# Attention with cluster masks: value products in two blocks a head, row maxima two to a key tile, cluster work a head sooner

### What is the reference?

```python
def _attn_ref(q, k, v, centroids):
    q_assign = np.argmax(np.einsum('bhsd,hcd->bhsc', q_n, c_n), axis=-1)   # 16 clusters
    k_assign = np.argmax(np.einsum('bhsd,hcd->bhsc', k_n, c_n), axis=-1)
    mask = q_assign[:, :, :, None] == k_assign[:, :, None, :]
    scores = scale * np.matmul(q, k.transpose(0, 1, 3, 2))
    scores = np.where(mask, scores, -1000000000.0)
    scores = scores - np.max(scores, axis=-1, keepdims=True)
    attn = np.exp(scores)
    attn = attn / (np.sum(attn, axis=-1, keepdims=True) + 1e-09)
    return np.matmul(attn, v)
```

### What does the change do?

- `ps_max` swaps its two banks; the turned maxima go to 256 columns of bank 3 and 512 of bank 7, and are copied in two parts.
- Value products of a head come in two blocks of three key tiles (after key tile 3, and after key tile 0 of the next head) and no longer in three of two.
- The products for the maxima of a head come two to a key tile: 0 to 3 in key tiles 4 and 5 of the head two before, 4 to 11 in key tiles 0 to 3 of the head before.
- Cluster products stand at key tile 0, and the chain behind them moves with them: `below_max` ahead of the even head's last add, `ranked` and `below_first` around the odd head's first add, `first_max` behind maximum 8, `one_hot` at key tile 3, `turn_rows` at the odd head's end.
- ScalarE rounds a pair's inputs in bunches of three and two, the last one a head later.
- The first head's one-hot rows are picked by 12 products with the identity, and copied from PSUM by VectorE and ScalarE; before, they were turned by VectorE and placed by eight transfers. Of 17 products that only keep TensorE running, 6 are left.

```diff
-        F_TURNED, F_BELOW, F_BELOW_FIRST, F_ROWS = (1, 4), (3, 9), (7, 13), (10, 14)
+        F_TURNED, F_BELOW, F_BELOW_FIRST, F_ROWS = (1, 4), (3, 9), (7, 12), 13
@@ gpsimd
             for h in range(FIRST, BH - 1):
+                if h == -1:
+                    below_max(1)
                 if h % 2 == 1 and pairs and G > 0:
-                    below_max(G)
+                    ranked(G)
                 if live(h):
                     add(h, 1)
                 if h % 2 == 1 and pairs and G > 0:
-                    ranked(G)
+                    below_first(G)
...
-                if h % 2 == 1 and pairs and G > 0:
-                    below_first(G)
                 if live(h):
                     add(h, 4)
+                if h % 2 == 0 and 2 <= (h + 4) // 2 < NPAIR and h >= 0:
+                    below_max((h + 4) // 2)
@@ scalar, copy_m
-                s.activation(q2[h // 2 % 2][0:1, h % 2, :].rearrange("o (e q) -> o e q", e=2), ps_m,
-                             ACT.Copy).then_inc(m_copied, 1)
+                for e in range(2):
+                    s.activation(q2[h // 2 % 2][0:1, h % 2, ROW * e:S if e else ROW], ps_m[e],
+                                 ACT.Copy).then_inc(m_copied, 1)
@@ scalar
-            place_key_rows(0)
+            act.wait_ge(first_picked, 2)
+            for half in range(2):
+                s.activation(first_rows_of(k1, half), picked(4 + half), ACT.Copy).then_inc(first_copied, 1)
...
-                        for n in {0: (0,), 1: (1, 2), 2: (3,), 3: (4,), 5: (5,)}.get(kt, ()):
+                        for n in {0: (0, 1, 2), 3: (3, 4)}.get(kt, ()):
                             round_heads(G, n)
...
-                    if odd and kt == 5:
-                        one_hot(G)
+                    if odd and h > 0 and kt == 3:
+                        one_hot(G)
+                    if kt == 3 and live(h + 1):
+                        copy_m(h + 1)
@@ vector
-                for w in range(2, U):
+                for w in range(4, U):
                     if live(h + 1):
                         take_max(h + 1, w)
-                    if rows and w == 4:
-                        turn_rows(GR)
-                    if odd and GO > 1 and w == 4:
-                        cluster_max(GO)
+                    if h % 2 == 0 and 2 < (h + 4) // 2 < NPAIR and w == 5:
+                        cluster_max((h + 4) // 2)
+                    if odd and h > 0 and w == 8:
+                        first_max(GO)
                 if live(h + 1):
                     join_max(h + 1)
-                if odd:
-                    first_max(GO)
...
                 if live(h - 1):
                     finish(h - 1)
+                if odd and h > 0:
+                    turn_rows(GO)
                 if live(h + 2):
-                    take_max(h + 2, 0)
-                    take_max(h + 2, 1)
+                    for w in range(4):
+                        take_max(h + 2, w)
@@ tensor
+            def pick_first_rows():
+                pe.wait_ge(first_act, F_HOT[0])
+                for bank, c in ((2, 0), (4, NCL)):
+                    for j in range(JT):
+                        at = C2 * j + c
+                        last = t.matmul(psum[0:D + NCL, bank + j // 3, P * (j % 3):P * (j % 3) + P],
+                                        hot_all[:, at:at + D + NCL], ident_r[:], start=True, stop=True)
+                    last.then_inc(first_picked, 1)
+            MAX_AT = ((4, 5), (6, 7), (8, 9), (10, 11), (0, 1), (2, 3))
...
+                if live(h):
+                    scores(h, kt, 0)
+                for w in some[:1]:
+                    maxima(of, w)
+                if live(h):
+                    scores(h, kt, 1)
+                for w in some[1:]:
+                    maxima(of, w)
+                if kt == 0 and live(h - 1):
+                    if h % 2 == 0 and (h + 4) // 2 < NPAIR:
                         cluster((h + 4) // 2)
+                    for j in range(3, KT):
+                        pv(h - 1, j)
...
+                if kt == 3 and live(h):
+                    if live(h - 1):
+                        denominators(h - 1)
+                    for j in range(3):
+                        pv(h, j)
+                if kt == 3 and live(h + 1):
+                    turn_m(h + 1)
```

More of the change, by code:

```diff
@@ L60, in attention_and_mlps @@
         psum = ctx.enter_context(nc.psum_tensor("psum", [P, 8, 512], F32))
-        ps_max = [psum[:, 3 + i, 0:HALF] for i in range(NM)]
-        ps_m = psum[0:1, 3:5, 0:HALF]
+        ps_max = [psum[:, 4 - i, 0:HALF] for i in range(NM)]
+        ROW = 2 * P
+        ps_m = [psum[0:1, 3, 0:ROW], psum[0:1, 7, 0:S - ROW]]
         ps_cluster = psum[:, 7, 0:2 * TG]
@@ L85, in attention_and_mlps @@
             sq = [sb_early(f"sq{i}", [P, G_TOK]) for i in range(2)]
-            cl_t, cl_d, cl_s, cl_w, hot = (sb_early(n, [P, 2, JT, C2]) for n in ("cl_t", "cl_d", "cl_s", "cl_w", "hot"))
+            cl_t, cl_d, cl_s, cl_w = (sb_early(n, [P, 2, JT, C2]) for n in ("cl_t", "cl_d", "cl_s", "cl_w"))
+            hot_all = sb_early("hot_all", [P, D + 2 * JT * C2], F32R)
             rows_t = sb_early("rows_t", [P, 2, TG])
+        hot = hot_all[:, D:].rearrange("p (h j c) -> p h j c", h=2, j=JT)
         p_all = [arena[:, S * i:S * i + S] for i in range(NP_)]
@@ L98, in attention_and_mlps @@
             "t1_hi", "t1_lo", "t2_hi", "t2_lo", "t3_hi"))
-        cl_end = sb("cl_end", [P, 2 * JT * C2 * 6 - 4 * G_TOK])
+        cl_end = sb("cl_end", [P, 2 * JT * C2 * 6 + D - 4 * G_TOK])
         cen, cen_sq, cen_n = sb("cen", [P, 2 * D]), sb("cen_sq", [P, D]), sb("cen_n", [P, 4])
@@ L128, in attention_and_mlps @@
         placed_first, still_set = sems("placed_first", 2), sem("still_set")
-        F_TURNED, F_BELOW, F_BELOW_FIRST, F_ROWS = (1, 4), (3, 9), (7, 13), (10, 14)
+        F_TURNED, F_BELOW, F_BELOW_FIRST, F_ROWS = (1, 4), (3, 9), (7, 12), 13
+        first_picked, first_copied = sem("first_picked"), sem("first_copied")
         F_SIGN, F_HOT = (1, 4), (3, 6)
@@ L310, in attention_and_mlps, with picked, first_rows_of @@
         y_act, y_dve = sem("y_act"), sem("y_dve")
+        def picked(bank):
+            return psum[D:D + NCL, bank, 0:HALF].rearrange("c (j g t) -> c j g t", j=JT // 2, g=NG)
+        def first_rows_of(t, half):
+            return t[0][D:D + NCL, 0, :].rearrange("c (g j t) -> c j g t", g=NG, j=JT)[
+                :, JT // 2 * half:JT // 2 * half + JT // 2]
         def later(j):
@@ L327, in p_of @@
             return p_all[(KT * h + kt) % NP_]
-        N_CONST, N_CONST_DVE = 7, 3
+        N_CONST, N_CONST_DVE = 7, 4
         block = ctx.enter_context(nc.Block())
@@ L358, in place_first_pair, with place_second_head @@
                 sp.dma_start(k1[0][0:D, 0].bitcast(F32), k2[0][D:P, 0].bitcast(F32)).then_inc(placed_first[0], DMA)
[L359 to L363, removed]
+            def place_second_head():
+                sp.wait_ge(first_dve, F_ROWS)
+                for g in range(NG):
+                    sp.dma_start(q1[0][D:D + NCL, 1, TG * g:TG * g + TG].bitcast(F32),
+                                 rows_t[32 * g:32 * g + NCL, 1]).then_inc(placed_first[1], DMA)
             def place_first(G):
@@ L418, in _ @@
                     place_second(G)
+                    if G == 0:
+                        place_last(0)
+                        place_second_head()
                 if h == BH - 2:
@@ L427, in _ @@
                     place_x(h - 1)
-                if h % 2 == 0 and 0 <= G < NPAIR:
+                if h % 2 == 0 and 0 < G < NPAIR:
                     place_last(G)
@@ L735, in first_hot, with place_key_rows @@
                              scale=BIG).then_inc(first_act, 1)
-            def place_key_rows(i):
-                act.wait_ge(first_dve, F_ROWS[i])
+            def place_key_rows():
+                act.wait_ge(first_dve, F_ROWS)
                 for g in range(NG):
-                    act.dma_start(k1[0][D:D + NCL, i, TG * g:TG * g + TG].bitcast(F32),
-                                  rows_t[32 * g + NCL:32 * g + 2 * NCL, i]).then_inc(placed_first[i], DMA)
+                    act.dma_start(k1[0][D:D + NCL, 1, TG * g:TG * g + TG].bitcast(F32),
+                                  rows_t[32 * g + NCL:32 * g + 2 * NCL, 1]).then_inc(placed_first[1], DMA)
             round_heads(0, 0)
@@ L755, in _ @@
             round_heads(0, 5)
-            place_key_rows(1)
+            place_key_rows()
             for h in range(FIRST, BH):
@@ L767, in _ @@
                     if even:
-                        for n in {0: (0,), 1: (1, 2), 2: (3,), 3: (4,), 5: (5,)}.get(kt, ()):
+                        for n in {0: (0, 1, 2), 3: (3, 4)}.get(kt, ()):
                             round_heads(G, n)
-                    if kt == 4 and live(h + 1):
-                        copy_m(h + 1)
-                    if odd and kt == 5:
-                        one_hot(G)
[L774 to L777, removed]
```

(130 more changed lines are left out.)

### What does the profiler show before the change?

How to read it: one execution, slowest core, us unless ns; L and a number is a source line. 1 busy time by engine, 2 the same in 40 slices (tenths; PEclk the granted TensorE clock), 3 DMA queues, 4 the chain that set the end, 5 groups by cost and what they waited for, 6 DMA issues and landing times. The chain is left out here.

```text
span 772.9 us, 10945 instructions
## 1 busy us (share of the span) xinstructions
PE 756.5 (98%) x3677; PEld 584.5 (76%) x3677; DVE 586.1 (76%) x918; ACT 382.5 (49%) x628; POOL 206.1 (27%) x151
## 2 busy tenths in 40 slices
PE   6899999999999999999999999999999999999998
PEld 4666666665657888888888888888888878888886
DVE  6587768776768554567888999999888898888644
ACT  5566766677574222344444443332356463353543
POOL 4589999999970100200000000000000000000000
PEclk9999999999999999999999999999999999999999
DMA  4434434442404323133223222121224112201242
GB/s 154 116 99 117 118 99 129 118 114 62 144 17 151 115 81 109 55 109 102 88 82 109 69 82 82 41 82 53 71 83 123 54 53 72 82 27 42 96 149 96
DMA packets 35921, 70.48 MB, mean 91 GB/s; under 512 B 6120, under 2 KB 10216, under 8 KB 35872
## 3 DMA queue, kind: packets, MB, share of 16 engines
q1 hardware_dynamic: 35248, 69.05, 28.8%
q10 hardware_dynamic: 624, 0.82, 0.3%
HBM read 52.50 MB, written 3.15 MB: 72 GB/s over the span
## 5 line engine op out<-in xcount | busy, mean ns | idle before, releaser
L1060 DVE TENSOR_REDUCE m_half<-psum 128x1 f32<-128x384 f32 x192 | 104.4, 557 | 51.7 <-PE psum L1616 51.0
L581 POOL TENSOR_TENSOR arena<-arena 128x768 f32<-128x768 f32 x75 | 137.3, 1831 | 19.9 <-ACT arena L660 15.8
L660 ACT ACTIVATE arena<-psum 128x384 f32<-128x384 f32 x192 | 87.6, 486 | 58.8 <-PE psum L1593 56.6
L1616 PE MATMUL psum<-k,q 80*128 80x384 f32 x192 | 72.2, 377 | 3.6 <-DMA k<-k 2.5
L1626 PE MATMUL psum<-arena,vv 128*64 128x384 f32 x384 | 72.6, 499 | 0.0
L1590 PE MATMUL psum<-q,k 81*128 81x384 f32 x192 | 66.0, 344 | 0.5 <-DMA q<-q 0.5
L1593 PE MATMUL psum<-q,k 128*128 128x384 f32 x192 | 65.1, 339 | 0.1
L1616 PEld LDWEIGHTS psum<-k,q 80*128 80x128 f32 x192 | 35.9, 187 | 36.3 <-issue 22.9
L1346 DVE TENSOR_TENSOR spare<-spare,psum 128x512 f32<-128x512 f32 (+1 forms) x63 | 51.1, 811 | 10.7 <-PE psum L1788 10.0
L1285 DVE TENSOR_TENSOR k<-raw_all,q 128x512 fp32r<-128x512 f32 x56 | 38.6, 689 | 25.7 <-ACT q L833 25.6
L833 ACT ACTIVATE q<-raw_all 128x512 fp32r<-128x512 f32 x56 | 35.1, 626 | 35.8 <-PE psum L1813 19.3
(11 more groups left out here) (276 smaller groups left out, 1860.5 us busy)
## 6 DMA issues: line engine op xcount, KB each, us to landing
raw_all<-w_dram SPq DMA_DIRECT2D x120, 256.0 KB, 2.7
raw_all<-qk_dram SPq DMA_DIRECT2D x8, 768.0 KB, 4.7
raw_all<-w_dram SPq DMA_DIRECT2D x12, 512.0 KB, 3.6
spare<-w_dram SPq DMA_DIRECT2D x20, 256.0 KB, 3.2
vv<-v_dram SPq DMA_DIRECT2D x8, 384.0 KB, 3.4
q<-lo SPq DMA_DIRECT2D x8, 384.0 KB
x_t<-misc SPq DMA_DIRECT2D x32, 96.0 KB, 2.2
k<-lo SPq DMA_DIRECT2D x8, 378.0 KB
```

The costliest lines, as they stand in the source:

```text
L581: g.tensor_tensor(acc[h % 2][:], first[:], p_of(h, i)[:], ALU.add).then_inc(added, 1)
L660: s.activation(p_of(h, kt)[:, HALF * e:HALF * e + HALF], psum[:, n % NS, 0:HALF], ACT.Exp, scale=SCALE).then_inc(exped, 1)
L1060: d.tensor_reduce(m_half[:, w // 2, w % 2:w % 2 + 1], ps_max[w % NM], AX.X, ALU.max).then_inc(max_taken, 1)
L1616: t.matmul(ps_max[w % NM], q1[p][0:KM, i, P * j:P * j + P], k1[p][0:KM, i, HALF * f:HALF * f + HALF], start=True, stop=True).then_inc(max_ ...
```

### How long did it take before?

| | |
|---|---|
| median of 3 runs | 774.75 us |
| the profiled execution, its own time | 774.53 us |
| its span | 772.9 us |
| granted TensorE clock, mean | 0.999 of full speed |
| TensorE busy | 756.5 us (98%) |
| VectorE busy | 586.1 us (76%) |
| ScalarE busy | 382.5 us (49%) |
| GpSimd busy | 206.1 us (27%), nearly all of it in attention |
| maxima on VectorE (line 1060), 192 | 104.4 us, 557 ns each |
| adds of exp tiles on GpSimd (line 581), 75 | 137.3 us, 1,831 ns each |
| value products (line 1626), 384 records | 72.6 us |
| score products (1590 and 1593), 384 records | 131.1 us |

### What was expected?

The prediction took TensorE, busy almost without a gap, to bound attention (25 to 232 us). It summed 774.75 + 9 for six pairs - 3.5 for last pairs and start to about 780, predicting 779.5 us, range 767 to 785.

### Faster or slower?

Slower: a run takes 1.8% more time than it did.

The changed kernel takes 788.16 us (median of 4 runs, 787.01 to 788.99) where the kernel before takes 774.85 (median of 4 runs, one more than above): 1.0175 times as long, interval 1.0159 to 1.0191, or 13.3 us more.

The account below looks back on a forecast made before the run.

Parts of the forecast that it names:

- a group of value products fewer saves 0.38 us a head: TensorE in attention: one value group fewer in each of 16 heads saves about 0.38 x 16 = 6 us.
- first_max waits for GpSimd's ranking, and a pair takes 27.4 us: VectorE in odd heads: first_max holds product 11 until 21.7 us, not 18.8; a pair takes 27.4 us, 1.5 more.
- GpSimd's long queue is the reason: GpSimd in a pair: adds start at about 5.9 us; five adds, two rests, subtraction and ranking end at 20.6 us.
- six pairs at +1.5 us make +9: Attention, the six pairs of heads that rank a later pair: each 1.5 us longer than before, +9 us.
- the last two pairs and the start give back 2 to 4: Attention's last two pairs of heads and its start: 2 to 4 us saved, entered as 3.5 in the sum.
- The start was forecast 1 us sooner: Start of attention: the first head's rows arrive about 1 us sooner by products and copies than through four queued transfers.
- The way named for the other side: Attention: GpSimd's chain outruns the ranking's slot, first_max never waits, 6 + 2.5 + 1 us saved: 765 us; faster 0.28.

### Why was the prediction right in direction and too small?

The forecast was 779.5 us, between 767 and 785; the kernel took 788.16, 13.3 us more than before.

**The main cause of the 13.3 us** is where the change put `first_max`, VectorE's reduction of GpSimd's ranked clusters. It stands behind maximum 8 of the odd head, in VectorE's in-order list, and its input comes 1.8 us later. Maxima 9 to 11 wait behind it, the products for them find both banks full, and TensorE stands for 2.0 us in five odd heads and for 1.0 in a sixth. With the end of that chain alone put back (first_max behind the last maximum, the one-hot rows made two key tiles later and turned in the next head) the kernel took 772.5 us, 15.6 less, and a pair 24.8 us, not 27.1.

**Right: a group of value products fewer saves 0.38 us a head.** That is 0.77 us a pair. With the waits out of the way a pair went from 25.75 to 24.82 us, 0.93 less; one wait of 0.24 us for moved keys, spread over four pairs, accounts for 0.06 of it. The step held.

**Right: first_max waits for GpSimd's ranking, and a pair takes 27.4 us.** It took 27.11, with product 11 late by 2.0 to 2.1 us where 2.9 was forecast.

**Half right: GpSimd's long queue is the reason.** With two of its five adds a head cut to half their columns (which leaves part of the exps out of the denominators), and no instruction moved, five of TensorE's waits fell from 2.0 to 0.95 us and the kernel to 778.7 us. The queue makes about 1.1 us of the 2.3 that a pair loses. The rest is, by the trace, the chain's own length: in that run GpSimd itself waited 0.49 us for ScalarE's sign, which comes after the exps of key tile 1, and sign, ranking and first_max follow one another. No run tested this part alone.

**Half right: six pairs at +1.5 us make +9.** Four undisturbed pairs in the middle were +1.37 us each. The fifth was +4.1, because TensorE's clock fell to 1.2 GHz at the end of its wait and was back at full only 6.4 us later. The prediction counted a wait as its own length and had no term for the clock.

**Wrong, and this is the step that put the time out of the range: "the last two pairs and the start give back 2 to 4".** The pair that ranks nothing gave back 2.0 us. The start and the end cost instead:
- The start was forecast 1 us sooner. The first head's maxima were indeed turned 1.24 us sooner (21.72 for 22.96 us). But the change sends the second head's query rows last in the queue. TensorE stood 2.3 us for them, then ran at 1.2 GHz for 10 us, and head 1's maxima were turned at 38.85 us, not 33.94. With these rows sent first they were turned 4.6 us sooner; with the wait only filled with spare products they were turned 3.1 us sooner, at full clock. So more of what head 1 lost was the clock than the wait. By the second head's turned maxima the changed kernel was 3.95 us behind, with 0.96 us of waiting for first_max in it.
- The end cost 3.2 us. The square root of the first token block now comes between exps and the copy of head 15's turned maxima, so Exp's table is loaded back (1.28 us) only after that copy. TensorE waited 1.6 us and then ran at 1.2 GHz for about 3.5. With one early Exp that moved the load the kernel took 785.0 us, 3.1 less.

In the profiled executions the change cost 14.2 us, where the forecast's terms add up to 5.5. Five pairs took 9.6 us more, not 7.5, with 2.8 for one stretch of slow clock. The start, with the sixth pair in it, took 3.95 more, not 0.5. The last two pairs and the feed-forward took 0.7 more, where 2.5 should have come back. So the start and the end make 6.6 of the 8.7 us that are missing. How many slow stretches a run gets differs from execution to execution, so 2 to 3 us of such a sum, the price of one stretch, are chance. The way named for the other side (765 us, if first_max waits for nothing) is close to what the change is worth with its three costs mended: with the chain's end put back, the query rows sent first and the early Exp, all together, the kernel took 767.7 us, 1.0% less than before.

### What carries over to other kernels?

Where an operation moves up in an in-order list, compare the time at which its input comes with the time of the new slot. An operation of 0.55 us cost 2.3 us a pair here, because the operations behind it in the list feed the bottleneck, and the work it waited for had not moved up as far as it had.

A wait of the bottleneck engine can cost more than its length where the engine's clock falls with it: a pair of heads with a wait of 2.0 us and such a fall took 29.95 us, those with the wait alone 27.11. A term for that belongs in the range. And time that is won ahead of such a wait can be lost in it: sending rows sooner won 4.6 us at head 1, and 1.7 were left one head later. So measure what an early edit gives behind the next wait, and not where it was made.

### What did the runs show of the hardware?

The granted clock fell with some waits and not with others like them. In the four profiled executions that kept first_max where the change puts it, with full adds, TensorE had 22 waits of 2.0 to 2.1 us in odd heads. With 9 of them the clock went to 1.2 GHz, between 0.5 us before the wait's end and 0.6 us after it, and stayed there for 3 to 7 us. Which ones changed from run to run (only at 184.5; at 45.6 and 182.8; at 74.8, 157.8 and 187.9; at 47.1, 157.2 and 187.3 us). With the six waits of 0.95 us in odd heads in the run with shortened adds it never fell, yet a wait of 0.95 us at 24.5 us, for the last transfer of q, was followed by a fall in the run with all three edits. The wait of about 1.6 us for exp near the end was followed by one in four runs and not in a fifth. Each of the slow stretches of attention began in a wait or within about 3 us of its end. The kernel before, with its longest wait in attention 1.3 us, had none in its profiled execution.

That idle time matters, the filled wait points to: same start of the next work, no fall there, in one profiled execution, where five others with a wait of 0.95 to 2.3 us at that place had a fall. The Trainium skill, page "TensorE: Matmul & The Clock Gate", section "What's actually happening", puts it as "the default state is throttled, and activity releases the throttle"; the runs agree in kind. Why one wait of 2 us comes with a fall and the next does not, they leave open.
